# The remaining 64 output channels of the down projection as four plain fp32 matmuls of 64 rows and 64 columns

### What is the reference?

```python
out = attn(x, weight)                 # (2, 4096, 192): 7-tap causal mixing, softmaxed taps, 8 heads
x = out.reshape(8192, 192)
# layer 1, d_model 192, d_ff 2048
h = x @ w_in
g = np.where(h >= 1, h, np.where(h <= -1, 0.0, (h + 1) ** 2 / 4))
x = g @ w_out
# layer 2, own weights, scalars s and b
h = x @ w_in
r = np.maximum(h, 0.0)
g = s * (r * r) + b
return g @ w_out
```

### What does the change do?

For each chunk, the 8 fp32r matmuls of the remaining channels (4 pairs, two behind each half of the main ones) are replaced by 4 plain fp32 matmuls, each with 64 rows and 64 columns of the array: token half `t` goes to output partitions `64 t` and up, row half `n` to bank `n` of `acc_rem`. They stand between the two halves of the main matmuls and read `g` itself, which becomes four buffers. `dn_rem` keeps the fp32 weights, without a low part. In layer 2 `g` lacks the shift `b`, so the sum of the weights times `b` is worked out once (`rem_sum`, `rem_bias`) and added when `acc_rem` is drained. The adding of the halves covers 128 partitions x 512 instead of 64 x 1024, the remaining channels are stored in two transfers instead of one, and the last two chunks use `rem` with 128 rows and 64 columns.

```diff
-        dn_rem = [sb(f"dn_rem{n}", [P, CH, 2, REM], F32R) for n in (1, 2)]
+        dn_rem = [sb(f"dn_rem{n}", [P, CH, REM]) for n in (1, 2)]
...
-        g = [sb(f"g{n}", [P, B, T]) for n in range(2)]
+        g = [sb(f"g{n}", [P, B, T]) for n in range(4)]
...
-        fold = shared[0:REM]
+        fold = shared[:, 0, :]
+        res_rem = shared[:, 1, :]
...
+        rem_sum = sb("rem_sum", [P, 2, REM])
+        rem_bias = sb("rem_bias", [P, 2])
...
-            return [(src[:, :, 0:P], dn_hi[layer][:, a:b, :], dn_lo[layer][:, a:b, :]),
-                    (src[:, :, P:D], dn_rem[layer][:, a:b, 0, :], dn_rem[layer][:, a:b, 1, :])]
+            return [(src[:, :, P:D], dn_rem[layer][:, a:b, :], None),
+                    (src[:, :, 0:P], dn_hi[layer][:, a:b, :], dn_lo[layer][:, a:b, :])]
...
-                nc.scalar.activation(fold, acc_rem[REM:P], ACT.Copy).then_inc(fold_ready, 1)
+                nc.scalar.activation(fold, acc_rem[:, 1, :], ACT.Copy).then_inc(fold_ready, 1)
...
+            act.wait_ge(bias_halves_ready, 1)
+            nc.scalar.activation(rem_bias[:, 1:2], bias_halves[1], ACT.Copy).then_inc(bias_step, 1)
+            act.wait_ge(bias_step, 1)
+            nc.scalar.activation(rem_bias[:, 0:1], bias_halves[0], ACT.Identity,
+                                 bias=rem_bias[:, 1:2]).then_inc(bias_step, 1)
...
-                    nc.vector.tensor_tensor(y_rem[0:REM], acc_rem[0:REM, 0, :], fold[:, 0, :],
-                                            ALU.add).then_inc(y_rem_ready, 1)
-                    dve.wait_ge(y_rem_ready, 2 * blk + 1)
-                    nc.vector.tensor_tensor(y_rem[REM:P], acc_rem[0:REM, 1, :], fold[:, 1, :],
-                                            ALU.add).then_inc(y_rem_ready, 1)
-                    dve.wait_ge(y_rem_ready, 2 * blk + 2)
+                    nc.vector.tensor_tensor(y_rem[:], acc_rem[:, 0, :], fold, ALU.add).then_inc(y_rem_ready, 1)
+                    dve.wait_ge(y_rem_ready, blk + 1)
                     dve.sem_inc(rem_drained, 1)
                 else:
-                    dve.wait_ge(stored, 32 * (blk + 1))
-                    nc.vector.tensor_tensor(res_rem[:], acc_rem[0:REM], fold, ALU.add).then_inc(rem_drained, 1)
+                    dve.wait_ge(stored, 48 * (blk + 1))
+                    dve.wait_ge(bias_step, 2)
+                    nc.vector.scalar_tensor_tensor(res_rem, acc_rem[:, 0, :], rem_bias[:, 0:1], fold,
+                                                   ALU.add, ALU.add).then_inc(rem_drained, 1)
+
+            def sum_rem_weights(n):
+
+                if n == 0:
+                    dve.wait_ge(w2_hi_done, parts(1, 8))
+                    nc.vector.reduce_sum(rem_sum[:, 0, :], dn_rem[1][:].rearrange("p j c -> p c j"),
+                                         AX.X).then_inc(rem_sum_step, 1)
+                else:
+                    dve.wait_ge(rem_sum_step, 1)
+                    nc.vector.tensor_copy(rem_sum[:, 1, :], rem_sum[:, 0, :]).then_inc(rem_sum_step, 1)
...
+                if S == 2 * CH:
+                    pe.wait_ge(bias_step, 2)
...
+            def down_rem(layer, j, S):
+
+                for t in range(B):
+                    for n, rows in enumerate(HALVES):
+                        nc.tensor.matmul(acc_rem[t * REM:(t + 1) * REM, n, :], dn_rem[layer][rows, j, :],
+                                         g[j % 4][rows, t, :], start=(j == 0),
+                                         stop=(j == CH - 1 or (n == 1 and S == 2 * NB * CH - 3)))
...
+            def down_main(layer, j, S, halves, opens, side):
+
+                k = j % 2
+                main = [(dn_hi[layer][:, j, :], g_hi[k]), (dn_lo[layer][:, j, :], g_hi[k]), (dn_hi[layer][:, j, :], g_lo[k])]
+                if side == 0:
+                    pe.wait_ge(hi_ready, S + 1)
+                for n, (w, v) in enumerate(main):
+                    if side == 0 and n == 2:
+                        pe.wait_ge(lo_ready, S + 1)
                     for t, rows in zip(halves, HALVES):
-                        last = nc.tensor.matmul(acc_rem[:, t, :], both[rows], hi[rows, t, :],
-                                                start=(side == 0), stop=False)
-                    if side == 0:
-                        last.then_inc(hi_rem_step, 1)
...
             def down(layer, j, S, P0):
 
-                k = j % 2
-                both = dn_rem[layer][:, j].rearrange("p a d -> p (a d)")
-                main = [(dn_hi[layer][:, j, :], g_hi[k]), (dn_lo[layer][:, j, :], g_hi[k]), (dn_hi[layer][:, j, :], g_lo[k])]
-                opens = j == 0 and not (isinstance(P0, int) and P0 == 0)
+                opens = j == 0
                 sides = ((0, 1), (1, 0)) if j % 2 == 0 else ((1, 0), (0, 1))
                 if opens:
                     pe.wait_ge(acc_drained, P0)
-                for side, halves in enumerate(sides):
-                    if side == 0:
-                        pe.wait_ge(hi_ready, S + 1)
-                    else:
-                        pe.wait_ge(main_step, S + 1)
-                    for n, (w, v) in enumerate(main):
-                        if side == 0 and n == 2:
-                            pe.wait_ge(lo_ready, S + 1)
-                        for t, rows in zip(halves, HALVES):
-                            last = nc.tensor.matmul(acc[:, t, :], w[rows], v[rows, t, :],
-                                                    start=(j == 0 and side == 0 and n == 0),
-                                                    stop=(j == CH - 1 and side == 1 and n == 2))
-                    if side == 0:
-                        last.then_inc(main_step, 1)
-                    if side == 1:
-                        pe.wait_ge(rem_own_done, S + 1)
-                    elif opens:
-                        pe.wait_ge(rem_drained, P0)
-                    for n, v in enumerate((g_hi[k], g_lo[k])):
-                        for t, rows in zip(halves, HALVES):
-                            last = nc.tensor.matmul(acc_rem[:, t, :], both[rows], v[rows, t, :],
-                                                    start=(j == 0 and side == 0 and n == 0),
-                                                    stop=(j == CH - 1 and side == 1 and n == 1))
-                    if side == 0:
-                        last.then_inc(rem_own_done, 1)
-                    else:
-                        last.then_inc(g_used, 1)
+                down_main(layer, j, S, sides[0], opens, 0)
+                if opens:
+                    pe.wait_ge(rem_drained, P0)
+                down_rem(layer, j, S)
+                pe.wait_ge(main_step, S + 1)
+                down_main(layer, j, S, sides[1], opens, 1)
...
+                def rem(j, t, stop=False):
+                    return nc.tensor.matmul(acc_rem[t * REM:(t + 1) * REM, 0, :], dn_rem[layer][:, j, :],
+                                            g[j % 4][:, t, :], start=False, stop=stop)
...
+            pe.wait_ge(rem_sum_step, 2)
+            pe.wait_ge(h_used, 2 * CH - 2)
+            for n, rows in enumerate(HALVES):
+                last = nc.tensor.matmul(bias_halves[n], rem_sum[rows].rearrange("p n c -> p (n c)"), shift[rows],
+                                        start=True, stop=True)
+            last.then_inc(bias_halves_ready, 1)
```

More of the change, by code:

```diff
@@ L112, in build @@
         spread_rem = h[0][:, 1, 0:TAPS]
+        bias_halves = [h[1][:, n, 0:1] for n in range(2)]
         weight_loaded = sem("weight_loaded")
@@ L171, in build @@
         main_step = sem("main_step")
-        rem_own_done = sem("rem_own_done")
+        rem_sum_step = sem("rem_sum_step")
+        bias_halves_ready = sem("bias_halves_ready")
+        bias_step = sem("bias_step")
         acc_drained = sem("acc_drained")
@@ L256, in lo_count @@
         def lo_count(n, side=None):
-            upto = LO_ORDER[:LO_ORDER.index((n, side)) + 1]
-            return sum(2 if W1[i][0] == "dn" else 1 for i, _ in upto)
+            return LO_ORDER.index((n, side)) + 1
         block = ctx.enter_context(nc.Block())
@@ L301, in _ @@
             load_x(1)
-            sp.wait_ge(dn_lo_first, 2)
+            sp.wait_ge(dn_lo_first, 1)
             load_w(0, 8)
@@ L315, in _ @@
                 else:
-                    sp.wait_ge(w2_lo_done, parts(1, n - 1))
+                    sp.wait_ge(w2_lo_done, n - 1)
                 load_w(1, n)
@@ L326, in _ @@
             last = slice((NB - 1) * T, NB * T)
+            sp.wait_ge(rem_drained, 2 * NB)
+            for t in range(B):
+                sp.dma_start(out[P:D, t, last], res_rem[t * REM:(t + 1) * REM]).then_inc(stored, 16)
             sp.wait_ge(acc_drained, 2 * NB)
             sp.dma_start(out[0:P, 0, last], res[:, 0, :]).then_inc(stored, 16)
[L329 to L332, removed]
             sp.wait_ge(acc_drained, 2 * NB + 1)
             sp.dma_start(out[0:P, 1, last], res[:, 1, :]).then_inc(stored, 16)
-            sp.wait_ge(stored, 32 * NB + 64)
+            sp.wait_ge(stored, 48 * NB + 64)
```

(133 more changed lines are left out.)

57 lines of the change are left out of this document (26 added, 31 removed).

### What does the profiler show before the change?

How to read it: one execution, slowest core, us unless ns; L and a number is a source line. 1 busy time by engine, 2 the same in 40 slices (tenths; PEclk the granted TensorE clock), 3 DMA queues, 4 the chain that set the end, 5 groups by cost and what they waited for, 6 DMA issues and landing times.

```text
span 1120.0 us, 22859 instructions
## 1 busy us (share of the span) xinstructions
PE 1114.0 (99%) x9718; PEld 916.0 (82%) x9718; DVE 855.2 (76%) x773; ACT 692.3 (62%) x691; POOL 12.7 (1%) x29
## 2 busy tenths in 40 slices
PE   9999999999999999999999999999999999999998
PEld 6888888888888888888888888888888888888886
DVE  8999878776787778867778777787767877766665
ACT  7878755576655665566654666556655566665554
POOL 4000000000000000000000000000000000000000
PEclk9999999999999999999999999999999999999999
DMA  5022100100000000010000100001000000000000
GB/s 168 22 67 67 30 1 1 30 30 1 1 1 30 29 1 1 1 35 24 1 1 2 56 1 1 1 27 32 1 1 1 1 29 1 1 1 1 29 1 29
DMA packets 13044, 21.30 MB, mean 19 GB/s; under 512 B 1184, under 2 KB 5792, under 8 KB 12960
## 3 DMA queue, kind: packets, MB, share of 16 engines
q1 hardware_dynamic: 12880, 19.99, 6.0%
q0 software_dynamic: 64, 0.00, 0.0%
q10 hardware_dynamic: 16, 0.00, 0.0%
HBM read 13.70 MB, written 6.29 MB: 18 GB/s over the span
## 4 chain that ended last, share of the span: by engine, by line
PE 99%; DVE 1%; ACT 0%; issue 0%; ACTq 0%
PE h L911 31%; PE acc L1004 31%; PE acc_rem L1015 20%; PE h L924 15%; DVE mixed L723 0%; DVE mixed_rem L733 0%; PE acc L1033 0%; PE acc_rem L1036 0%; ACT L536 0%; PE acc L958 0%; PE acc L1094 0%; PE acc_rem L1094 0%; DVE x_lo L834 0%; PE h L1141 0%; ACTq L534 0%
## 5 line engine op out<-in xcount | busy, mean ns | idle before, releaser
L631 DVE SCALAR_TENSOR_TENSOR g<-r,scale,h 128x1024 f32<-128x1024 f32 x128 | 161.9, 1278 | 94.2 <-ACT r L414 94.1
L437 ACT ACTIVATE g_hi<-g,shift 128x1024 fp32r<-128x1024 f32 x127 | 146.6, 1154 | 114.1 <-PE acc_rem L1015 104.9
L411 ACT ACTIVATE r<-h,half 128x1024 f32<-128x1024 f32 x126 | 136.0, 1113 | 113.4 <-PE h L924 113.0
L414 ACT ACTIVATE r<-h 128x1024 f32<-128x1024 f32 x128 | 127.4, 1025 | 126.9 <-PE h L924 123.4
L911 PE MATMUL h<-x_rem,up_rem_hi 64*128 64x512 f32 x1016 | 197.8, 386 | 0.0
L1004 PE MATMUL acc<-g_lo,dn_hi 64*128 64x512 f32 x1012 | 197.0, 386 | 0.0
L1004 PE MATMUL acc<-g_hi,dn_hi 64*128 64x512 f32 x1012 | 197.0, 386 | 0.0
L1004 PE MATMUL acc<-g_hi,dn_lo 64*128 64x512 f32 x1012 | 197.0, 386 | 0.0
L1015 PE MATMUL acc_rem<-g_hi,dn_rem 64*128 64x512 f32 x1012 | 197.0, 386 | 0.0
L1015 PE MATMUL acc_rem<-g_lo,dn_rem 64*128 64x512 f32 x1012 | 197.0, 386 | 0.0
L655 DVE SCALAR_TENSOR_TENSOR g_lo<-g,shift,g_hi 128x1024 fp32r<-128x1024 f32 x127 | 162.8, 1282 | 35.0 <-ACT g_hi L437 34.9
(11 more groups left out here) (184 smaller groups left out, 1377.7 us busy)
## 6 DMA issues: line engine op xcount, KB each, us to landing
xraw<-in_x SPq DMA_DIRECT2D x7, 518.0 KB, 4.2
out<-res SPq DMA_DIRECT2D x7, 512.0 KB, 3.3
stage<-in_moe_w_out SPq DMA_DIRECT2D x6, 384.0 KB, 3.5
xraw_rem<-in_x SPq DMA_DIRECT2D x14, 129.5 KB, 4.1
out<-res_rem SPq DMA_DIRECT2D x7, 256.0 KB, 3.5
stage<-in_moe_w_in SPq DMA_DIRECT2D x6, 256.0 KB, 4.9
stage<-in_moe_w_in SPq DMA_DIRECT2D x2, 512.0 KB, 5.2
xraw<-in_x SPq DMA_DIRECT2D x2, 256.0 KB, 2.9
```

The source lines that it names most:

```text
L411: nc.scalar.activation(r[k][:], h[k][:], ACT.Relu, scale=0.5, bias=half[:, 0:1]).then_inc(r_ready if two else relu_done[k], 1)
L414: nc.scalar.activation(r[k][:], h[k][:], ACT.Relu).then_inc(r_ready, 1)
L437: nc.scalar.activation(dst[:], g[k][:], ACT.Identity, bias=shift[:, 0:1]).then_inc(hi_ready, 1)
L631: nc.vector.scalar_tensor_tensor(g[k][:], r[k][:], scale[:, 0:1], h[k][:], ALU.mult, ALU.mult).then_inc(h_used, 1)
```

### How long did it take before?

| | |
|---|---|
| time, median of 3 runs | 1122.11 us |
| profiled execution, span | 1120.0 us |
| PE busy | 1114.0 us, 99% |
| PE weight load busy | 916.0 us, 82% |
| DVE busy | 855.2 us, 76% |
| ACT busy | 692.3 us, 62% |
| chain that ended last | PE 99%, DVE 1% |
| of it PE acc_rem (L1015) | 20% |
| of it PE acc (L1004) | 31% |
| TensorE clock granted | digit 9 (90% or more of full speed) in all 40 slices |

### Did it help?

Slower: a run takes 7.8% more time than it did.

The changed kernel took 1209.99 us (median of 4 runs, 1209.82 to 1210.33) against 1122.39 us of the kernel before in the same session: ratio 1.078, 95% interval 1.0767 to 1.0794. It is slower by 88 us. The forecast was 1110 us in a range of 1103 to 1180 us.

What follows compares the result with a forecast made beforehand. The prediction took TensorE, busy 99% of the span, to set the time. From 1122.1 us it took 13 us for the cheaper chunks and added 1 us for the bias sum: 1110 us, range 1103 to 1180 us.

Steps and rivals of the forecast that it cites:

- The bound: Whole kernel: TensorE sets the time, busy 99% of the span, so only TensorE time of a chunk counts.
- The overlap of the four quarters: Each chunk's four new fp32 matmuls run side by side in 0.86 us, saving 12 to 13 us over some 254 chunks.
- the order of issue: In each chunk's new matmuls: TensorE begins matmuls only in order, so the four take up to 2.1 us.
- column halves would not overlap: In each chunk's new matmuls: the two column halves may not overlap at all, 1.7 us.
- the change of shape: Twice a chunk, a change in the used array's shape may drain it; 0.2 us where 64 rows give way to 128.
- strongest danger: Two changes of the used array's shape a chunk cost 0.35 us net, 1212 us in all; slower overall given 0.39.
- The gain without the change of shape: Per chunk, four removed pairs worth 906 ns against 0.86 us for the new matmuls: about 0.05 us gained.
- the four removed pairs: In each chunk, the removed fp32r pairs of the remaining channels, 226.5 ns a pair, are worth 906 ns.

### Why was the prediction wrong?

**The main cause.** Each of 254 chunks now leaves the shape of 64 rows by 128 columns for 64 by 64 and comes back, and such a visit costs TensorE 0.37 to 0.39 us beyond what it streams. Four runs give that price. Without a change of columns, plain fp32 on 128 columns (which leaves out half of the remaining channels' product at the same streaming time) took 1120.0 us (no visit); with two chunks in one visit and the main matmuls reordered it took 1161.4 us (128 visits); as changed 1210.0 us (254 visits); with the same work cut into two visits 1299.1 us (492 visits). The steps are 0.32, 0.39 and 0.37 us a visit. The first is low because the run without visits pays 0.886 us a chunk for its fp32 pair (below), 0.03 us more than the 0.858 us that it streams; with that counted in, the first step is 0.38 us too. At 0.39 us a visit less the 0.05 us that four pairs of 0.906 us lose to 0.858 us of streaming, 254 chunks lose 86 us; the measured loss is 88 us.

**What TensorE does in it.** In the steady stream the weights of a matmul are loaded under the one before: the load starts 0.22 us ahead of its matmul. At a change of shape the load starts together with its matmul, 0.32 us after the start of the last pair instead of 0.23 us; the same happens on the way back, where the first pair follows 1.02 us after the start of 0.86 us of streaming and the second pair after 0.34 us more instead of 0.23 us. No semaphore is named. That the array runs empty first is what the Trainium skill states (TensorEngine Tiling (Array Packing), Key Properties: changing the tiling mode, not just the tile, drains TensorE; its list of modes has 64 x 128 and 64 x 64 as two). The trace fits it, in that no load or matmul of the new shape begins in those 0.32 us, but it does not show the array empty, since the ends of matmuls in it are modelled. The page has no price, and here the pair of changes costs 0.37 to 0.39 us. How that divides into emptying and the load that is not hidden was not separated.

**The bound was right.** TensorE was said to set the time, at 99% of the span; after the change it is still 99%, VectorE fell from 855.2 to 849.8 us busy and ScalarE from 692.3 to 681.3 us, and none of that shows in the time.

**The overlap of the four quarters was right.** The forecast had them run together in 0.86 us and named as dangers that the order of issue would stretch them to 2.1 us or that column halves would not overlap, 1.7 us. The eight instructions lie within 1.09 us of records, and eight more in the same visit add 0.86 us. That refutes both. The Trainium skill says the same of smaller tiles (TensorE: Matmul & The Clock Gate, Part 3: Packing small matmuls).

**The step that failed.** The forecast put the change of shape at nothing in its sum, on the ground that no row showed a cost for columns and that overlap was therefore likelier. It joined two questions, whether quarters overlap and whether going to them is free. The trace of the kernel before had a price for the second: where 64 rows gave way to 128 at the end, 0.2 us were lost. From it the forecast worked out 2 x 0.2 - 0.05 = 0.35 us a chunk and 1212 us in all as its strongest danger; measured are 0.34 us and 1210 us. So the term was seen and rightly sized, and it was left out of the sum because there the rows changed and here the columns do. With two matmuls of 128 rows and 64 columns, where both change, the kernel took 1212.5 us, 2.5 us from the changed kernel: the two kinds of change cost the same. When an event in a trace has a price, a neighbour of its kind should be taken at that price until something shows it free.

**The gain without the change of shape stays open.** The forecast put it at 0.05 us a chunk. Windows over the same 680 us (matmul instructions in brackets), for the kernel before, the changed one, the one with plain fp32 on 128 columns and the one with two chunks in a reordered visit:

```profile
370.00:1050.00 680.00, 680.00 (x6004) 1.00 0.03 9
```

```profile
370.00:1050.00 680.00, 680.00 (x5564) 1.00 0.03 10
```

```profile
370.00:1050.00 680.00, 680.00 (x5397) 1.00 0.03 9
```

```profile
370.00:1050.00 680.00, 680.00 (x5812) 1.00 0.03 10
```

With 38, 38, 34 and 38 instructions a chunk that is 4.304, 4.644, 4.284 and 4.446 us. Fifteen pairs at 0.2265 us are 3.398 us, so the four removed pairs were worth 0.906 us, as forecast. What takes their place is less sure. On 128 columns, plain fp32 without any visit costs 0.886 us, a gain of 0.02 us a chunk, 5 us in all, and that kernel as a whole is 2.2 us faster than the kernel before. But the two kernels with the four quarters differ by half a visit a chunk and by 0.198 us. By that a visit costs 0.396 us and a chunk without one 4.248 us: a gain of 0.056 us, near the forecast. No kernel had the quarters without the visits, so a free change of shape would have gained something between 0.2% and the forecast 1.1%.

**Could fewer visits save it?** With two chunks in a visit and no bare wait the kernel took 1161.4 us, still 39 us more than the kernel before. Halving the visits gave 0.386 us for each one saved. At that rate another 101 of the 128 would have to go, which is an estimate of more than nine chunks in one visit, and `g` kept for all of them. Reckoned with the 4.284 us of fp32 on 128 columns it takes more than 18, and a phase has 16. Neither was run. Of the versions that do the whole work none beats the kernel before.

### What carries over to other kernels?

Before matmuls are packed into a smaller part of the array, count how often the stream would go there and back: here a round trip cost 0.37 to 0.39 us, as much as 1.6 to 1.7 of the pairs of 512 columns that surround it, and the packing saved at most some 0.05 us a trip. Give such work its own long stretch, or keep the shape of its neighbours. When matmuls are moved away from between two others, ask what wait they had been covering: halving the round trips gained 1.9 us at first and 48.6 us once the order left no bare wait.

### What did the runs show that was not expected?

TensorE's wait for its own semaphore right behind the matmuls that set it costs 0.33 us, nearly as much as a round trip to another shape: with most of the 64 x 64 matmuls left out, two steps took 0.78 us instead of 0.45 us. As at a change of shape, the next weight load starts together with its matmul. In the kernel before the matmuls of the remaining channels covered this wait in every chunk.

Four plain fp32 matmuls on the four quarters take the same time as two on 128 rows and 64 columns (1210.0 and 1212.5 us) and the visits look alike in the trace (1.02 and 1.01 us from their start to the next pair), with 8 instructions or with 4. fp32r matmuls on 64 columns were not run, so whether they would pay the same is open.
